# Attention and two MoE layers on one core: the prologue's order rebuilt, and fewer pieces of the first weight split ahead of the first slot

**Trace summary.** How to read it: one execution, slowest core, us unless ns; L and a number is a source line. 1 busy time by engine, 2 the same in 40 slices (tenths; PEclk the granted TensorE clock), 3 DMA queues, 4 the chain that set the end, 5 groups by cost and what they waited for, 6 DMA issues and landing times.

```text
span 991.0 us, 19531 instructions
## 1 busy us (share of the span) xinstructions
PE 934.5 (94%) x7692; PEld 715.1 (72%) x7692; DVE 654.3 (66%) x1430; ACT 601.6 (61%) x1189; POOL 55.4 (6%) x62
## 2 busy tenths in 40 slices
PE   6768889799999999999999999999999999999896
PEld 4557767577777777777777777777777777877563
DVE  4767878988876667666766676666766766663232
ACT  2767768877666666666666666666565655563332
POOL 1200000000000000000000000000000000000000
PEclk9878999899999999999999999999999999999898
DMA  9953431122111101111111111001102000000000
GB/s 269 306 169 117 108 96 33 43 57 65 54 25 33 22 14 23 33 22 15 23 32 23 14 23 34 22 15 25 32 2 36 1 22 1 4 21 2 3 22 21
DMA packets 97178, 46.72 MB, mean 47 GB/s; under 512 B 62336, under 2 KB 93248, under 8 KB 97088
## 3 DMA queue, kind: packets, MB, share of 16 engines
q1 hardware_dynamic: 96800, 45.48, 17.6%
q10 hardware_dynamic: 288, 0.00, 0.0%
HBM read 40.70 MB, written 4.72 MB: 46 GB/s over the span
## 4 chain that ended last, share of the span: by engine, by line
PE 80%; DVE 9%; issue 3%; ACT 3%; DMA 2%; SPq 2%; ACTq 0%; DVEq 0%
PE psum L629 17%; PE psum L631 17%; PE psum L630 17%; PE psum L727 6%; PE psum L728 6%; PE psum L729 6%; PE psum L614 3%; PE psum L567 3%; PE psum L593 2%; DVE w_lo L1107 2%; PE psum L509 1%; DVE temps L1175 1%; DMA y_rows<-small 1%; DMA temps<-moe_w_in 1%; SPq L346 1%
## 5 line engine op out<-in xcount | busy, mean ns | idle before, releaser
L629 PE MATMUL psum<-x_hi,w_hi 128*128 128x256 f16 x576 | 158.6, 275 | 4.5 <-DVE x_lo L1091 4.3
L629 PE MATMUL psum<-g,w_hi 128*128 128x256 f16 x576 | 158.4, 275 | 3.9 <-DVE g L1196 2.9
L630 PE MATMUL psum<-g,w_hi 128*128 128x256 f16 x576 | 158.5, 275 | 0.0
L631 PE MATMUL psum<-g,w_lo 128*128 128x256 f16 x576 | 158.4, 275 | 0.0
L630 PE MATMUL psum<-x_lo,w_hi 128*128 128x256 f16 x576 | 157.9, 274 | 0.0
L631 PE MATMUL psum<-x_hi,w_lo 128*128 128x256 f16 x576 | 157.7, 274 | 0.0
L629 PE MATMUL psum<-late,w_hi 128*128 128x256 f16 x576 | 157.0, 273 | 0.0
L630 PE MATMUL psum<-late,w_hi 128*128 128x256 f16 x576 | 157.0, 273 | 0.0
L631 PE MATMUL psum<-late,w_lo 128*128 128x256 f16 x576 | 157.0, 273 | 0.0
L885 ACT ACTIVATE temps<-psum,small 128x512 f32<-128x512 f32 x72 | 49.3, 685 | 149.6 <-PE psum L631 149.6
L1070 DVE CUSTOM_DVE_ANT_0 score<-psum,rel 128x256 f32<-128x256 f32 (+1 forms) x144 | 51.0, 391 | 98.0 <-PE psum L567 76.0
(11 more groups left out here) (139 smaller groups left out, 1840.6 us busy)
## 6 DMA issues: line engine op xcount, KB each, us to landing
late<-moe_w_in SPq DMA_DIRECT2D x13, 512.0 KB, 6.0
v_in<-v SPq DMA_DIRECT2D x19, 256.0 KB, 3.0
q_in<-q SPq DMA_DIRECT2D x16, 256.0 KB, 3.3
k_in<-k SPq DMA_DIRECT2D x16, 256.0 KB, 3.8
out<-final SPq DMA_DIRECT2D x16, 256.0 KB, 2.0
late<-moe_w_out SPq DMA_DIRECT2D x7, 512.0 KB, 4.1
w_hi<-moe_w_out SPq DMA_DIRECT2D x6, 512.0 KB, 6.9
w_lo<-moe_w_out SPq DMA_DIRECT2D x6, 512.0 KB, 6.9
```

The costliest lines, as they stand in the source:

```text
L629: pe.matmul(out_ap, ws[0], ms[0], start=first, stop=False, skip_group_check=True)
L630: pe.matmul(out_ap, ws[0], ms[1], start=False, stop=False, skip_group_check=True)
L631: return pe.matmul(out_ap, ws[1], ms[0], start=False, stop=last, skip_group_check=True)
```

**Timings so far.**

- median of 3 runs: 990.9 us (990.37 to 993.07)
- the profiled execution, its time: 992.75 us
- its span: 991.0 us
- PE busy: 934.5 us (94%)
- DVE busy: 654.3 us (66%)
- ACT busy: 601.6 us (61%)
- POOL busy: 55.4 us (6%)

**Reference program.**

```python
# attention: B, H, S, D = 4, 8, 576, 64; window 128, a slope per head
scores = scale * q @ k^T + slopes * (-|rel|), masked outside 0 <= rel < 128
attn = exp(scores - max) / sum;  out = attn @ v        # (2304 tokens, 512)
# layer 1: w_in 512 x 2048, w_out 2048 x 512
h = x @ w_in
P = a[0] + a[1]*h + a[2]*h*h + a[3]*h*h*h
Q = 1.0 + abs(b[0])*abs(h) + abs(b[1])*h*h
x = (P / (Q + 1e-6)) @ w_out
# layer 2: the same shapes
h = x @ w_in2;  g = where(h > 0, h, exp(min(h, 0)) - 1);  out = g @ w_out2
```

**Patch.** What it does, part by part:

1. **Two score buffers in the prologue.** Odd units write their scores into memory of `g1` (`score_of`), so `bias_scores(u)` waits for the exponent of unit u - 2, no longer for that of u - 1.
2. **Order of the prologue's lists.** On PE `qk` comes ahead of `turn`, and the grams between `turn` and `pv`. On DVE the bias comes first, and the reciprocals of unit u come in the slot after it, behind the next bias. The queries and keys of the next block have banks of their own. On SyncE the second block's q and k are asked for after two pieces of `w_in` instead of four, the third block's directly after `v`. `distances()` stands ahead of `copy_queries(0)`.
3. **One exchange per range.** PE multiplies the column of maxima, broadcast to 128 x 128, by the identity (`top_over`); every partition gets the whole row, and DVE reduces it (`top_scales`). `top_turn` and `top_across` go. `qk` from unit 1 to 24 waits until the ranges of earlier slots are done.
4. **The ranges move.** The three grams of `v` are spread over slots -10 and -9 (range in -9); the grams of `w_in` over -7 to -2 (range in -2); all of `w_out` in slot 0 (was -4 to -2, range in -1), `v`'s second in slot 1. Of the ranges in slots 4 and 8 the DVE chain stands behind `rational`.
5. **Five pieces of `w_in` ahead of slot 0**, all at the end of slot -2 (ACT) and in slot -1 (DVE). The other three go to slots 0, 1 and 3; `w_out`'s go to slots 1 (two), 2 (two), 3, 4 and 5 (two).
6. **Slots 0 to 13 on PE:** `up1` always first. Before, `pv` and `qk` came ahead of `up1` in the slot after a range.
7. **`factors1(1)` leaves DVE's slot 7** for POOL (`other_tiles`, 15 small instructions); three short parts of it stay on DVE in slots 4 to 6 (`bound_step`).

```diff
-ORDER = [(0, n) for n in (0, 5, 6, 7, 1, 2, 3, 4)] + [(1, n) for n in range(8)]
+ORDER = [(0, n) for n in (0, 5, 6, 7, 1, 2, 3)] + [(1, n) for n in range(4)] + [(0, 4)] + [(1, n) for n in range(4, 8)]
-SPLIT_AT = (-4, -4, -3, -3, -2, -2, -1, -1) + (0, 0, 1, 1, 2, 3, 4, 5)
+SPLIT_AT = (-1, -1, -1, -1, -1, 0) + (1, 1, 1, 2, 2) + (3, 3, 4, 5, 5)
-TOP_AT = (FIRST, -5, -1, 2, 4, 8)
-GRAM_AT = ((FIRST,) * 3, (-9, -9, -8, -8, -7, -7, -6, -6), (-4, -4, -3, -3, -3, -2, -2, -2), (0,) * 5 + (1,) * 4,
-           (4,) * 8, (8,) * 8)
-MAGNITUDES, FACTORS = -7, (-2, 7)
+TOP_AT = (-9, -2, 0, 2, 4, 8)
+GRAM_AT = ((FIRST, -9, -9), (-7, -7, -6, -5, -4, -3, -3, -2), (0,) * 8, (1,) * 9, (4,) * 8, (8,) * 8)
+MAGNITUDES, FACTORS = -7, -2
+BOUND_AT = (4, 5, 6)
...
+        def score_of(u):
+            return score_too if u % 2 and FIRST + u < 0 else score
...
             load_v(0)
-            for n in range(4):
+            for n in range(2):
                 load_piece(0, n, raw[0, n])
             load_qk(1)
             load_v(1)
-            for n in range(4, 8):
+            for n in range(2, 8):
                 load_piece(0, n, raw[0, n])
             load_v(2)
+            load_qk(2)
...
             def top_over(n):
-                pe.wait_ge(top_found, n + 1)
-                pe.matmul(ps_top[:, 2 * P:2 * P + 1], top_low[0:1].broadcast_to([1, P]), ident[0:1, 0:1],
+                pe.wait_ge(largest_found, n + 1)
...
+                pe.matmul(top_bank(n)[:, P:2 * P], largest[:, n:n + 1].broadcast_to([P, P]), ident,
                           start=True, stop=True).then_inc(top_spread, 1)
...
 qk():
+                if FIRST <= u + FIRST - 1 < LATE:
+                    pe.wait_ge(top_done, sum(at < u + FIRST for at in TOP_AT))
...
                 elif s < LATE:
-                    for j in range(2) if not tops_at(s - 1) else ():
-                        up1(up, j)
+                    up1(up, 0)
+                    up1(up, 1)
                     pv()
                     qk()
-                    for j in range(2) if tops_at(s - 1) else ():
-                        up1(up, j)
                     next_queries()
+                    down1(down, 0)
                     for n, j in grams_at(s):
                         gram(n, j)
-                    down1(down, 0)
...
 top_scales():
-                found, one = ps_top[:, 2 * P:2 * P + 1], slice(i, i + 1)
+                chain(dve.tensor_reduce(norm, top_bank(n)[:, P:2 * P], op=ALU.max, axis=XY.X))
```

More of the change, by code:

```diff
@@ L443, in _ @@
                     bounce_y((s - Y_BOUNCE) // FS)
-                for g in range(2, BLOCKS):
+                for g in range(3, BLOCKS):
                     if FIRST + 4 * g - 5 == s:
                         load_qk(g)
-                    if RING <= g <= FULL and FIRST + 4 * g - 4 == s:
+                    if g <= FULL and FIRST + 4 * g - 4 == s:
                         load_v(g)
@@ L458, in _ @@
                         load_vp(n)
[L459 to L462, removed]
+                if 0 <= s < 4:
+                    sp.wait_ge(w_lowed, lows_done(0, s))
+                    load_piece(2, s + 4, raw[2, s + 4])
                 if s == TOP_AT[3]:
@@ L478, in _, with chain @@
         def _(pool):
+            chained = 0
+            def chain(instruction, signals=1):
+                nonlocal chained
+                chained += signals
+                instruction.then_inc(pool_steps, 1)
+                pool.wait_ge(pool_steps, chained)
             def normalise(u):
@@ L502, in gram @@
                 pe.wait_ge(loaded, 16)
-                if j == 0 and n == 3:
-                    pe.wait_ge(largest_found, 2)
                 if j == 0 and TOP_AT[n] >= 4:
-                    pe.wait_ge(poly, 2 * TOP_AT[n])
+                    pe.wait_ge(biased, made[0])
                 for c in range(count):
@@ L825, in exponent @@
                     at = 2 * (u % 2) + h
-                    last = act.activation(prob[:, u % 2, h, 0:nk], score[:, h, 0:nk], ACT.Exp,
+                    last = act.activation(prob[:, u % 2, h, 0:nk], score_of(u)[:, h, 0:nk], ACT.Exp,
                                           scale=-1.0, bias=lowest[:, at:at + 1], accum_out=total[:, at:at + 1])
@@ L951, in _ @@
                         copy_probs()
+                    if made[0] == 4 * made[3] - 1:
+                        made[3] += 1
+                        copy_keys(made[3] - 1)
                     exponent()
@@ L1255, in _ @@
                     copy_y((s - Y_COPY) // FS)
-                if s == FACTORS[1]:
-                    factors1(1)
-                    for e in range(2):
-                        chain(dve.tensor_scalar(unscale_y[e], w_inv[:, 1:2], g_inv[:, e:e + 1], None, ALU.mult))
                 if s < LATE:
-                    if s < 0:
-                        for n in tops_at(s):
-                            if s > FIRST:
-                                column_norms(n)
                     bias_scores()
@@ L1293, in _ @@
                         magnitudes()
-                    if s == FACTORS[0]:
-                        factors1(0)
+                    if s == FACTORS:
+                        factors1()
                     if s >= 0:
                         rational(s)
+                    for n in tops_at(s):
+                        if n >= 4:
+                            top_scales(n)
+                    if s in BOUND_AT:
+                        bound_step(BOUND_AT.index(s))
                 else:
```

160 lines of the change are left out of this document (104 added, 56 removed).

**Predicted.** PE was taken to bound slot 14 onward, with the prologue and slots 0 to 13 read as chains with no engine full. Gains 14.0 - 3.9 + 2.2 + 0.7 = 13.0 us gave 977.9 us, range 969 to 986 with rivals A and B.

**Effect.** The kernel now needs 0.77% less time.

The changed kernel took 984.1 us in the median of four runs (982.38 to 984.96), the kernel before 990.6 beside it: a ratio of 0.9923 (95% interval 0.9909 to 0.9936). The forecast was 977.9, in a range of 969 to 986. The sign and the range hold; the gain is half of the 13 us forecast. Measured once more (the first experiment) it was 9.7 us, so the half is itself known only to some 3 us.

What follows compares the result with a forecast made beforehand.

Steps and rivals of the forecast that it cites:

- Term 1: Prologue start to v's first range: first bias at about 10.3, range done and qk(2) free to start near 15.0.
- Term 2: Prologue attention up to w_in's range: its scale at 36.3, before 32.2; lower end 30.4 (the data), upper end 38.5.
- rival A: Prologue is at its data, not at PE: scale at 31, start of evac1(0) at 43.5, total 973; chance 0.18.
- Term 3: From the scale of w_in to E(0), the start of evac1(0): E(0) at 48.5, gain 14.0 us.
- Term 4: Slots 0 to 2 get longer: 11.7, 10.8 and 12.3 us, sum 34.8 against 30.94 before, loss 3.9.
- The transfers do not decide here: Slots 0 to 2: w_out was multiplied without a wait at 46 before and is wanted at 50.
- Term 5: Slots 3 to 7: factors1(1) chain -3.8, low parts +2.4, up1(5) -1.7, new qk(15) wait +0.9; gain 2.2 us.
- The small instructions on POOL: POOL's 15 small instructions and the three parts on DVE: taken as 0, with ends 0 and 3 us.
- Term 6: Slots 8 and 9: up1(9) first, maxima no longer ahead of the polynomial, matrix 3's scale 2.1 later; gain 0.7 us.
- Rival C: Slots 0 to 9: PE stays at half clock, 22 us lost, total 1013; chance 0.06.
- Rival B: Slots 0 to 5: each 1.2 us longer through in-order lists assumed to overlap, 7 us more, 985; chance 0.17.

Runs made afterwards that it cites:

- the first experiment: The changed kernel measured again with no edit, beside the kernel before: 983.7 us, ratio 0.9903.
- both edits: Changed kernel with matrix 2's loads ahead of v's fourth block on SyncE, and slot 2's maxima and both low parts earlier on DVE: 977.4 us, ratio 0.9838.

**Why the prediction was right or wrong.**

- **Term 1** held: first bias 10.31 (forecast 10.3), `qk(2)` at 15.71 (15.0).
- **Term 2** was 2.0 us short: the scale of w_in came at 38.33 instead of 36.3. The pace of units 4 to 6 was as walked (2.3 and 2.9). Short were the start (0.6), units 2 and 3 (2.5 and 4.5, not 2.0 and 4.0; `pv` took 0.69 there and 0.44 in the next two units, at full clock) and the exchange (2.7, not 2.1); unit 7 took 3.6, not 3.9. The text has two slips: it says two units of 2.0 between `qk(2)` and unit 3 where its 32.4 counts one (there is one, and with two the scale would stand at 38.3, near what came, by accident), and the ends of terms 2 and 5 as written give 972 to 983, not 974 to 982. Its lower end, the data, did not decide, so rival A falls.
- **Term 3** held in length: from the scale to E(0) 12.1 us, 12.2 forecast, with `up1(0)` at half clock as expected. Gain to E(0) 12.1 instead of 14.0.
- **Term 4** is the step that failed. Slots 0 and 1 took 10.9 and 9.9, less than the 11.7 and 10.8 I gave them. Slot 2 took 16.4, not 12.3. I named piece (1, 3) as needed by `down1(0)`, but priced its place only against `rational`, not behind the second half of the range, which itself waits for PE. With that order mended slot 2 was 12.0.
- **"The transfers do not decide here"** was wrong one slot past the ones it was said of. I compared the data for `w_out` alone; with the later splits of part 5 two loads of matrix 2 also come to stand behind `v(4)` in SyncE's list, and I did not walk that list. Cost 3.5 us by the medians, 2.3 to 4.2 in slot 4 by the traces.
- **Term 5:** the 3.8 for the chain was exact as DVE's time, and slot 7 went from 12.35 to 8.55. Its price in time is higher: 6.9 with both edits in place (5.6 in slot 7, where the clock falls with it), 5.1 in the kernel before (4.3 in slot 7). Without the transfer's wait slots 3 to 7 took 42.3 us, a gain of 4.4, not 2.2: the low parts priced at 2.4 in slots 3 and 5 cost 0.8 at most there, and slot 4, where `up1(5)` now stands ahead of `qk`, was 1.5 shorter (2.6 longer again in the run that undoes this). In the changed kernel slot 4's wait for the transfer and its slow matmuls ate nearly all of it.
- **The small instructions on POOL** cost nothing that shows, as taken. One met a low part. Timeline of DVE and POOL in the changed kernel:

```profile
81.22 1.87 POOL L510 TENSOR_SCALAR small<-small 128x1 f32<-128x1 f32 x1 [34.40 <-DVEq L1185]
82.32 0.69 DVE L1239 SCALAR_TENSOR_TENSOR temps<-temps 128x512 f32<-128x512 f32 x1
...
84.71 0.28 POOL L514 TENSOR_SCALAR small<-small 128x1 f32<-128x1 f32 x1
```

  It began 0.11 us after the low part at 81.11 and took 1.87 us, until 83.09; that low part kept its 1.28. DVE's next instruction, which also reads two tensors of SBUF, ended at 83.01. The one at 84.71, with no such DVE instruction beside it, took 0.28. This is the order of things which the Trainium skill (*SBUF — State Buffer*, section *Who interferes with whom*) gives; the trace agrees here, and it did not reach the end, as nothing waited for POOL.
- **Term 6** gave 1.4, forecast 0.7.
- **The clock.** Rival C at its full size did not come, but its mechanism decided slot 13, which I had left out as unchanged. Together the three places of low clock cost 4.3 us (977.4 against 973.1; 4.0 by the ratios), measured on the version with both edits.
- **Rival B** had the time (985) and the wrong mechanism. Not 1.2 us in each slot: two places, of 3.3 and 3.5 us, and the clock in slot 13.
- That the version with both edits lands (977.4) at the forecast 977.9 is partly luck. The kernel before took 993.4 in its batch, so it gained 16.0, not 13.0. Its E(0) is 4.0 later than forecast (a first bias at 11.43, and 41.1 from there against 38.2), slots 0 to 2 are 1.9 shorter (32.9), slots 3 to 7 2.2 shorter, and slots 10 to 13 1.4 longer.

**What to carry to other kernels.**

When a change moves loads or splits to later steps, walk the list of the engine that issues the DMAs too: what matters is which semaphore wait each load now stands behind, not when its data are wanted. Walk an exchange between two in-order engines as a loop, and ask at each of its ends what long work of the other engine stands ahead. And where a kernel is bound by PE, a wait in front of a matmul block is priced with the block behind it at half clock; dummy matmuls in that wait can recover the clock without shortening the wait, if they reach close to the real work.

**What the runs showed of the hardware.**

- In slot 13 a wait of PE that cost nothing in itself cost the slot 1.4 to 2.3 us through the clock: 3.65 us idle, then `pv` 1.12 instead of 0.66 and `qk` 1.23 instead of 0.70. Sixteen matmuls of 0.12 us in that wait brought the granted clock of the slot from 0.76 (0.87 with both edits) to 1.00. Where the low clock falls matters as much: before the change it fell at the head of the same slot, and cost nothing. Of the Trainium skill, *TensorE: Matmul & The Clock Gate* (Part 1) says that an idle array falls to half rate; it holds here in slots -1, 2 and 13.
- After 4.89 us of waiting a block of 24 matmuls ran at 1.2 GHz throughout, 5.3 us against 2.8. So a DVE chain of 3.8 us had a price of 5.6 in its slot.
- In the prologue the exchange over partitions by one matmul with a broadcast column took 2.7 us from the row maxima to the scale, where transposing there and back took 3.9.
- Instructions of POOL on one to four columns took 0.19 to 0.34 us each; the like on DVE take 0.13 to 0.28. Those that began while a DVE instruction with two tensors of SBUF was running took 0.50 to 1.88 and ended 0.05 to 0.22 us after it, or after the last of several that followed each other. They paid because no one waited for them.
